# Token pieces that lie together, the inverse stage in place, and the spectral sums moved to GpSimd

### Which function is being tuned?

```python
X = np.fft.rfft(x, axis=1)
F = (filt_r + 1j * filt_i)[None, :, :]
y = np.fft.irfft(X * F, n=x.shape[1], axis=1)

gate = 1.0 / (1.0 + np.exp(-(x @ w_gate)))      # 256 -> 1536
x = gate * (x @ w_val) @ w_out                  # 1536 -> 256

h = x @ w_in                                    # 256 -> 2048
out = (h * (1.0 / (1.0 + np.exp(-1.702 * h)))) @ w_out2
```

### What does the change do?

The host orders the tokens so that each of the eight pieces of `x_dram` is one stretch of memory (`time_maps`, `x_rows`). The cross products no longer go in place: ScalarE writes the swapped halves to PSUM banks of `pre`, and VectorE writes the cross products to SBUF (`crossed`). GpSimd makes the foreground's sums (`sum_ready`); VectorE still makes those of the background. Stage C follows three steps behind B instead of two, and its outputs are written over the spectrum that B has read (`b_main`, `b_tail`) and no longer over `w1_raw`. The pieces of the spectrum, of the filters and of the C stores are cut otherwise, the early C stores take 16 rows instead of 12, and the loads of weights 1 and 2 are issued ahead of the remaining C stores, that of 3 ahead of the wait for them. ScalarE waits for the C stores before it writes the tokens of tile 1, which lie over `b_main`.

```diff
 GAP1, GAP2 = 10, 6
-BC_PIECES = [(0, 2), (2, 4), (4, 8), (8, 12), (12, 16), (16, 20), (20, 24)]
-C_PIECES = [(0, 4), (4, 8), (8, 12), (12, 16), (16, 20), (20, 22), (22, 24)]
-EARLY = 12
+BC_PIECES = [(0, 2), (2, 4), (4, 6), (6, 10), (10, 14), (14, 18), (18, 20), (20, 24)]
+C_PIECES = [(0, 6), (6, 10), (10, 14), (14, 18), (18, 22), (22, 24)]
+MAIN = 18
+EARLY = 16
+C_LAG = 3
...
 TOKENS = BATCH * SEQ
...
     slot = (u * N1 + v) * H2 + w
-    row, i = slot // NH, slot % NH
+    n = NH // X_PIECES
+    piece, row, i = slot // (2 * ROWS * n), slot // n % (2 * ROWS), slot % n
+    i = piece * n + i
     n1, n2 = row // ROWS * NH + i, row % ROWS
...
     order = order.transpose(0, 2, 1).reshape(N2, -1)
...
         fft_work = at("fft_work", [W1_COLS])
-        place[0] = w1_place
-        c_fg = at("c_fg", [W1_COLS])
         place[0] = w2_place
...
         place[0] = mlp_place
-        filt_fg = at("filt_fg", [2, 20, DIM])
+        filt_fg = at("filt_fg", [2, MAIN, DIM])
+        b_tail = at("b_tail", [K2 - MAIN, DIM])
         place[0] = bg_place
-        b_fg = at("b_fg", [K2, DIM])
+        b_main = at("b_main", [MAIN, DIM])
         place[0] = bg_place
...
         place[0] = bg_place
...
-        last_filt = fft_work[:, W1_COLS - 8 * DIM:W1_COLS].rearrange("p (f k c) -> p f k c", f=2, k=4)
+        filt_18 = fft_work[:, 3 * FF1 + FF1 // 3:4 * FF1].rearrange("p (f k c) -> p f k c", f=2, k=2)
+        filt_20 = fft_work[:, W1_COLS - 8 * DIM:W1_COLS].rearrange("p (f k c) -> p f k c", f=2, k=4)
...
-            return filt_fg[:, :, k0:k1, :] if k0 < 20 else last_filt[:, :, k0 - 20:k1 - 20, :]
+            if k0 < MAIN:
+                return filt_fg[:, :, k0:k1, :]
+            return filt_18 if k0 == 18 and k1 == 20 else filt_20[:, :, k0 - 20:k1 - 20, :]
+
+        def spectrum(k0, k1):
+
+            return b_main[:, k0:k1, :] if k0 < MAIN else b_tail[:, k0 - MAIN:k1 - MAIN, :]
...
             if j < BC_CHUNKS:
...
         def b_in(j):
-            return b_fg[:, 2 * j:2 * j + 2, :] if j < BC_CHUNKS else b_bg[:, j % 2, :, :]
+            return spectrum(2 * j, 2 * j + 2) if j < BC_CHUNKS else b_bg[:, j % 2, :, :]
         def swap(j):
+            return pair(pre[:, j % 3, :]) if j < BC_CHUNKS else swap_bg[:, :, :]
+
+        def crossed(j):
             return spare(*((0, 0), (0, 1), (2, 1))[j % 3]) if j < BC_CHUNKS else swap_bg[:, :, :]
...
-        c_main = c_fg[:, 0:4 * FF1].rearrange("p (m n) -> p m n", m=4)[:, :, FF1 // 3:FF1]
-        c_rest = c_fg[:, W1_COLS - 8 * DIM:W1_COLS]
-
-        def c_part(k0, k1):
-
-            if k0 < 16:
-                m, k = k0 // 4, k0 % 4
-                return c_main[:, m, k * DIM:(k + k1 - k0) * DIM].rearrange("p (k c) -> p k c", c=DIM)
-            return c_rest[:, (k0 - 16) * DIM:(k1 - 16) * DIM].rearrange("p (k c) -> p k c", c=DIM)
-
         def c_out(j):
-            return c_part(2 * j, 2 * j + 2) if j < BC_CHUNKS else c_bg[:, :, :]
-
-        def pair(ap):
-
-            return ap.rearrange("p (n c) -> p n c", n=2)
+            return spectrum(2 * j, 2 * j + 2) if j < BC_CHUNKS else c_bg[:, :, :]
...
             return (x1h, x1l) if t == 1 else (xh, xl)
...
-        x_rows = x_in.rearrange("g p w (b c) -> (g p w) b c", b=BATCH).rearrange("(p s) b c -> p s b c", s=NH)
+        x_rows = x_in.rearrange("g p w (b c) -> (g p w) b c", b=BATCH).rearrange("(p r s) b c -> p r s b c", p=X_PIECES, s=NH // X_PIECES)
...
                 sp.dma_start(x_fg[0:2 * ROWS, p * n:(p + 1) * n, :, :],
-                             x_rows[:, p * n:(p + 1) * n, :, :]).then_inc(x_loaded[p], 16)
+                             x_rows[p, :, :, :, :]).then_inc(x_loaded[p], 16)
...
                 k0, k1 = BC_PIECES[p]
...
                     sp.dma_start(c_dram[0, 0:EARLY, r * K2 + k0:r * K2 + k1, :],
-                                 c_part(k0, k1)[r * M1:r * M1 + EARLY, :, :]).then_inc(c0_stored, 16)
+                                 spectrum(k0, k1)[r * M1:r * M1 + EARLY, :, :]).then_inc(c0_stored, 16)
...
                 for r in range(2):
-                    part = slice(r * M1 + EARLY, (r + 1) * M1)
-                    sp.dma_start(c_dram[0, EARLY:M1, r * K2:r * K2 + 16, :]
-                                 .rearrange("n (m k) c -> n m (k c)", m=4),
-                                 c_main[part, :, :]).then_inc(c_stored, 16)
-                    sp.dma_start(c_dram[0, EARLY:M1, r * K2 + 16:(r + 1) * K2, :].rearrange("n k c -> n (k c)"),
-                                 c_rest[part, :]).then_inc(c_stored, 16)
+                    for k0, k1 in ((0, MAIN), (MAIN, K2)):
+                        sp.dma_start(c_dram[0, EARLY:M1, r * K2 + k0:r * K2 + k1, :],
+                                     spectrum(k0, k1)[r * M1 + EARLY:(r + 1) * M1, :, :]).then_inc(c_stored, 16)
...
                 if t:
...
             load_d(0)
-            load_w1(1)
+            for u in (1, 2):
+                load_w1(u)
             store_c_rest()
+            load_w1(3)
             sp.wait_ge(c_stored, 64)
-            load_w1(2)
             load_d(1)
-            for u in range(3, W1_UNITS):
+            for u in (4, 5):
                 load_w1(u)
...
             store_a1(0, 2 * GAP1)
...
         def _(pool):
+            for j in range(BC_CHUNKS):
+                pool.wait_ge(direct_ready, j + 1)
+                pool.wait_ge(cross_ready, 2 * (j + 1))
+                nc.gpsimd.tensor_tensor(prod(j), prod(j), crossed(j), ALU.add).then_inc(sum_ready, 1)
             out_tiles = out.rearrange("(k p) n -> p k n", p=P)
...
                 pool.wait_ge(out_ready, t + 1)
...
-                back = 2 if j < BC_CHUNKS else 0
-                if j - back - 1 >= 0:
-                    act.wait_ge(prod_ready, j - back)
+                if 3 <= j < BC_CHUNKS:
+                    act.wait_ge(cross_ready, 2 * (j - 2))
+                if j > BC_CHUNKS:
+                    act.wait_ge(prod_ready, j - BC_CHUNKS)
+                if j == 0:
+                    act.wait_ge(a_evac, A_CHUNKS + GAP1)
                 act.wait_ge(b_done, j + 1)
...
                     nc.scalar.copy(flat(swap(j)[h * M1:(h + 1) * M1, :, :]),
...
                 evac_a(a)
-            for j in range(BC_CHUNKS + 2):
+            for j in range(BC_CHUNKS + C_LAG):
                 if j < BC_CHUNKS:
...
                     high_of_w1(0)
-                if j >= 2:
-                    evac_c(j - 2)
+                if j >= C_LAG:
+                    evac_c(j - C_LAG)
             for k in range(KD):
...
             def cross(j):
+                if 3 <= j < BC_CHUNKS:
+                    dve.wait_ge(sum_ready, j - 2)
                 for i in range(2):
-                    nc.vector.scalar_tensor_tensor(swap(j)[:, i, :], swap(j)[:, i, :],
+                    nc.vector.scalar_tensor_tensor(crossed(j)[:, i, :], swap(j)[:, i, :],
                                                    swap_sign[:, k2_of(j) + i:k2_of(j) + i + 1],
...
                                                    op1=ALU.mult).then_inc(cross_ready, 1)
...
             def low_of_w1(u):
+                if u == 0:
+                    dve.wait_ge(sum_ready, BC_CHUNKS)
                 dve.wait_ge(w1h_ready, 2 * (u + 1))
...
                     nc.vector.tensor_tensor(dst, src, high.bitcast(F32), ALU.subtract).then_inc(w1_ready, 1)
...
                 direct(j)
-                if j:
-                    add(j - 1)
                 cross(j)
-            add(BC_CHUNKS - 1)
             low_of_w1(0)
...
                 late_evac_a(a)
...
                     pe.wait_ge(a_evac, A_CHUNKS + GAP1)
+                    pe.wait_ge(cross_ready, 2 * BC_CHUNKS)
                 if late >= 3:
...
                 i = 2 * (a % A_CHUNKS)
...
             def stage_c(j):
-                pe.wait_ge(prod_ready, j + 1)
+                if j < BC_CHUNKS:
+                    pe.wait_ge(sum_ready, j + 1)
+                else:
+                    pe.wait_ge(prod_ready, j + 1 - BC_CHUNKS)
                 if j < BC_CHUNKS:
...
                         pe.wait_ge(a_evac, A_CHUNKS + GAP1)
...
                 stage_a(a)
-            for j in range(BC_CHUNKS + 2):
+            for j in range(BC_CHUNKS + C_LAG):
                 if j < BC_CHUNKS:
                     stage_b(j)
-                if j >= 2:
-                    stage_c(j - 2)
+                if j >= C_LAG:
+                    stage_c(j - C_LAG)
             for a in range(A_CHUNKS + GAP1, 2 * A_CHUNKS):
...
             for k in range(KD):
```

More of the change, by code:

```diff
@@ L234, in spectral_mlp, with pair @@
         mat_d = mats[0:2 * SLOTS, 3, :]
+        def pair(ap):
+            return ap.rearrange("p (n c) -> p n c", n=2)
         def a_bank(a):
@@ L315, in spectral_mlp @@
         b_done, swap_ready, direct_ready = sem("b_done"), sem("swap_ready"), sem("direct_ready")
-        cross_ready, prod_ready = sem("cross_ready"), sem("prod_ready")
+        cross_ready, prod_ready, sum_ready = sem("cross_ready"), sem("prod_ready"), sem("sum_ready")
```

(6 more changed lines are left out.)

### What did one profiled run look like?

One profiled execution on the slowest core, in us unless ns is written; L12 is line 12 of the kernel. 1 busy time (PEld: TensorE's weight loads), 2 busy tenths in 40 slices (PEclk: granted clock), 3 DMA queues, 4 the chain that ended last, 5 costly groups with the idle time before them and its releaser, 6 DMA issues.

```text
span 1238.0 us, 13669 instructions
## 1 busy us (share of the span) xinstructions
PE 1207.0 (97%) x5358; PEld 981.9 (79%) x5358; DVE 698.6 (56%) x1167; ACT 319.0 (26%) x518; POOL 9.0 (1%) x16
## 2 busy tenths in 40 slices
PE   6879999999999999999999999999999999999998
PEld 2247888888888877888888988888888888889887
DVE  0565576646646655665654654654654664664665
ACT  3642332212212233232221221221221221221221
POOL 0000000000000000000000000000000000000000
PEclk9999999999999999999999999999999999999999
DMA  9958200100200043032200100000000010000000
GB/s 246 381 164 285 97 1 1 37 1 1 74 18 1 27 119 93 1 94 69 47 17 1 23 16 1 20 17 1 18 23 1 1 33 1 1 8 10 1 17 15
DMA packets 33611, 61.24 MB, mean 49 GB/s; under 512 B 2652, under 2 KB 22076, under 8 KB 32164
## 3 DMA queue, kind: packets, MB, share of 16 engines
q1 hardware_dynamic: 31596, 53.95, 14.6%
q0 software_dynamic: 1664, 6.16, 1.2%
q10 hardware_dynamic: 288, 0.27, 0.1%
HBM read 41.63 MB, written 18.74 MB: 49 GB/s over the span
## 4 chain that ended last, share of the span: by engine, by line
PE 92%; DMA 5%; SPq 1%; DVE 1%; ACT 1%; issue 1%; POOL 0%; DVEq 0%; ACTq 0%
PE pre L785 17%; PE pre L787 17%; PE pre L786 17%; PE acc L785 12%; PE acc L787 12%; PE acc L786 12%; PE fft L760 2%; DMA x_fg<-x_dram 2%; DMA c_scratch<-c_fg 1%; PE fft L735 1%; PE fft L748 1%; DMA filt_fg<-filt_dram 1%; PE pre L748 0%; DMA w_raw<-w_dram 0%; DMA a_scratch<-a_fg 0%
## 5 line engine op out<-in xcount | busy, mean ns | idle before, releaser
L670 DVE TENSOR_TENSOR gated<-sig,pre 128x512 f32<-128x512 f32 (+1 forms) x336 | 227.1, 676 | 412.5 <-PE pre L787 256.6
L549 ACT ACTIVATE sig<-pre 128x512 f32<-128x512 f32 (+1 forms) x336 | 198.3, 590 | 794.9 <-PE pre L787 785.9
L677 DVE TENSOR_TENSOR gl<-gated,gh 128x512 fp32r<-128x512 f32 (+1 forms) x336 | 228.9, 681 | 11.6
L785 PE MATMUL pre<-xh,w1h 128*128 128x512 f32 (+1 forms) x528 | 204.0, 386 | 5.2 <-DVE w1l L635 3.8
L787 PE MATMUL pre<-xh,w1l 128*128 128x512 f32 (+1 forms) x528 | 203.9, 386 | 0.0
L786 PE MATMUL pre<-xl,w1h 128*128 128x512 f32 (+1 forms) x528 | 203.7, 386 | 0.0
L675 DVE CAST gh<-gated 128x512 fp32r<-128x512 f32 (+1 forms) x336 | 141.8, 422 | 35.8 <-DVE gated L670 1.8
L785 PE MATMUL acc<-gh,w2h 128*128 128x512 f32 (+1 forms) x384 | 150.5, 392 | 0.0
L787 PE MATMUL acc<-gh,w2l 128*128 128x512 f32 (+1 forms) x384 | 148.0, 385 | 0.0
L785 PE MATMUL pre<-yh,w2h 128*128 128x512 f32 (+1 forms) x384 | 148.0, 385 | 0.0
L786 PE MATMUL acc<-gl,w2h 128*128 128x512 f32 (+1 forms) x384 | 147.9, 385 | 0.0
(11 more groups left out here) (70 smaller groups left out, 893.4 us busy)
## 6 DMA issues: line engine op xcount, KB each, us to landing
x_fg<-x_dram SPq DMA_DIRECT2D x8, 768.0 KB, 16.0
filt_bg<-filt_dram SPq DMA_DIRECT2D x12, 512.0 KB, 4.0
out_dram<-y_sb POOLq DMA_DIRECT2D x10, 512.0 KB, 3.1
filt_fg<-filt_dram SPq DMA_DIRECT2D x4, 1024.0 KB, 12.3
w_raw<-w_dram SPq DMA_DIRECT2D x4, 1024.0 KB, 7.9
d_in<-c_scratch SPq DMA_DIRECT2D x12, 288.0 KB, 4.2
a_scratch<-a_fg SPq DMA_DIRECT2D x16, 192.0 KB, 11.8
w_raw<-w_dram SPq DMA_DIRECT2D x6, 512.0 KB, 6.9
```

The source lines that it names most:

```text
L549: nc.scalar.activation(sig[:, n % 2, 0:w], pre[:, bank, 0:w], ACT.Sigmoid, scale=scale).then_inc(sig_ready, 1)
L670: nc.vector.tensor_tensor(gated[:, n % 2, 0:w], sig[:, n % 2, 0:w], pre[:, other, 0:w], ALU.mult).then_inc(gated_ready, 1)
L677: nc.vector.tensor_tensor(gl[:, n % RING, 0:w], gated[:, n % 2, 0:w], gh[:, n % RING, 0:w].bitcast(F32), ALU.subtract).then_inc(split_read ...
L785: nc.tensor.matmul(dst, wh, h, start=start, stop=False)
```

### What were the times without the change?

| | |
|---|---|
| median of 3 runs | 1239.71 us (1237.7 to 1240.21) |
| the profiled execution | 1239.81 us, span 1238.0 us |
| busy in the span: PE / DVE / ACT / POOL | 97% / 56% / 26% / 1% |
| PE busy by slice of 31 us | 0.6, 0.8, 0.7, 0.9 and then 0.9 or more |
| granted TensorE clock | 1.00, but 0.91 from 100 to 120 us |
| chain that ended last | PE 92%, DMA 5% |
| x_fg<-x_dram | 8 issues of 768 KB |

### What was predicted before the run?

The prediction left the last 1,130 us of back-to-back matmuls unchanged and took VectorE to bound the spectral loop ahead. Token load 6, loop 5 and weights 2 make 13 us off 1239.7, so 1227 us, range 1218 to 1237.

### What happened to the run time?

Change in run time: -0.31%.

The changed kernel takes 1234.92 us (median of 7 runs, 1233.62 to 1236.38) against 1239.71 us before (7 runs beside them, 1237.70 to 1240.86). The ratio is 0.9969, with a 95% interval of 0.9958 to 0.998. Run again beside the later experiments it gave 0.9953 (0.9935 to 0.9971). So it is 4 to 6 us faster, where 13 were forecast. The profiled execution took 1235.3 us, with a span of 1233.5.

The account below looks back on a forecast made before the run.

Parts of the forecast that it names:

- the term for the token load: Token load before the transform: contiguous reads at 370 to 400 GB/s take 16 to 17 us instead of 25; 6 us counted.
- The loop: Spectral loop of 12 steps: 12 x 0.48 = 5.7 us less, minus 1 for the longer drain, leaving 5 us.
- The new step: One spectral loop step after the change: about 1.85 us, with GpSimd's guessed 1.0 to 1.6 us hidden.
- The account of the old step: Spectral loop before: VectorE's products and sum add to 2.33 us per step, 28 us over 12 steps, so VectorE bounds it.
- The weights: Weight loads: units 1 and 2 no longer wait for the C stores; 2 to 3 us return, 2 counted.
- The mechanism feared for the other side: Spectral loop: GpSimd's sum takes over 3 us or holds up VectorE; about 1246 us with pitch not the cause; slower 0.07.

### Why the direction was right and the size wrong

The main cause of the measured gain is the shorter B to C loop (swapped halves in PSUM, a third step of lag, outputs in place, sums on GpSimd and new pieces, taken together): the last C output is copied at 70.5 us instead of 73.0, the stores and the first tile behind it follow, and the wait of 2.79 us for the low half of weight unit 2, with the low clock behind that wait, goes away. With the order of the weight loads and the 16 early rows both undone, and the loop kept, the kernel took 1234.4 us, beside 1234.1 for the full change and 1239.0 before; with the 16 rows alone put into the kernel before, it took 1238.6 us. The forecast of 1227 us missed by 8 us, of which the term for the token load makes 6, though its range (1218 to 1237) holds 1234.9.

- **Token load, forecast 6 us, measured none.** The step that failed was to take the 64 KB pitch of the reads for the cause of 250 GB/s. With the pieces contiguous the load runs at 245 GB/s and lands at 29.6 instead of 29.4 us. Spread over 128 partitions instead of 96 it ran at 425 GB/s and landed at 21.3 us. This is the largest term that was wrong. The filters that I compared with differ from the tokens in pitch and in partitions, and I looked at the pitch only. What is shown is that at 96 partitions the pitch makes no difference; whether a pitch of 64 KB would hold a load over 128 partitions below 425 GB/s was not run. Nor would the 6 us have reached the end: of the 8.3 us that the load over 128 partitions gained, the last C kept 4.9 and the end 3.2, in one execution.
- **The loop, forecast 5 us, measured 2.5.** The new step was right in mechanism and nearly in size: in the chain it is 1.72 us, two copies of 0.56 and one of 0.58 on ScalarE (forecast 1.85), and GpSimd's 1.27 us is hidden. The account of the old step was not. It added the durations of VectorE's four operations to 2.33 us and concluded that VectorE bounds the loop and that the sum on it is the price. But the direct product and the sum take up 0.60 us each from start to start, where each is shown as 0.68 us long, and the two cross products 0.79 together, so a step of them is 2.0 us, and the 2.37 us that a step really took came from VectorE's wait of some 0.7 us in every second step for the swapped halves from ScalarE. With all of the new loop but the sums, which were put back on VectorE, the step is 1.98 us: the sums are worth 0.26 us of the 0.65, and it was luck that the sum of the durations came near the old step. The forecast also left out the start. B of the fourth chunk waits for its piece of the spectrum until 47.92 us, the first C stands behind it in TensorE's order, both then run at the lower clock, and VectorE waits 3.3 us for that C before it can reuse a buffer. The direct product of the fourth chunk starts at 51.36 us, where it started at 49.38. So the loop lost 2 us before it ran at the new pace. The new cut of the pieces bears on it: before, the fourth chunk was in the third piece of the spectrum, for which B waited until 44.09 us; now it is in the fourth. What the cut costs or gives was not run alone. One profile is not the last word on the 2.5 us: from the landing of the tokens to the last C, five executions with the whole new loop and the same token load took 39.5 to 40.9 us, and two with the old one 43.4 and 43.6. With the sums put back on VectorE it was 41.8 us, and the kernel took 1236.3 us, which is not clear of the noise.
- **The weights, forecast 2 us from the new order, measured none from it.** With only the order undone the kernel took 1232.9 us. The 4.7 us between unit 1 and the second tile (19.80 us before, 15.13 after) are the wait of 2.79 us and the low clock behind it, and they were gained through the loop. That a gain of about the forecast size came at the weights was luck: not the order made it, but stores that ended sooner because the loop did.
- **The clock, not in the sum.** The forecast took each us of the loop as a us of the end. In the profile the loop's 2.5 us are spent by 90.6 us: stage D takes 3.57 us instead of 2.87, and from the first product to the first use of unit 1 it takes 8.51 us instead of 6.74, together 2.5 us, with a granted clock of 0.50 from 80 to 86 us. With three matmuls in TensorE's idle time there, the clock stayed at 1.00, that stretch took 6.76 us, and the kernel took 1230.9 us, 3 to 4 us less than the change alone (1234.1 and 1234.9 us). By the Trainium skill, TensorE: Matmul & The Clock Gate, section "What's actually happening", the gate knows a half and a full level and follows how busy TensorE has been; the slices of 0.50 and 1.00 here agree. So the changed kernel loses some 3 us there. That the kernel before loses less is not shown: its profile, which has the full clock up to 101 us, is one execution; in 28 others the mean granted clock was 0.991 to 0.997, in eleven of the changed kernel 0.993 to 0.996, and the kernel before with 16 early rows had 0.52 from 81 to 88 us. Nor were the matmuls tried in it. The clock is a loss that the sum had left out, but how much of the 8 us missed is due to it stays open.

The mechanism feared for the other side, a GpSimd sum that takes 3 us or slows VectorE at the memory, did not occur (1.27 us, and 475 ns for a cross product that took 478).

### What carries over to other kernels?

Before a slow transfer is put down to its addresses, compare it with a fast one in every respect, the number of partitions first: here 96 against 128 was worth 245 against 425 GB/s, and at 96 the pitch nothing. Do not take the sum of an engine's durations for its pace: read the distance from one start to the next, and whether the engine waits between them. When a stage ahead of a TensorE-bound stretch is shortened, read the granted clock behind it, in more than one execution; a few unused matmuls in the idle gaps that remained gave some 3 us here. Follow the order of a queue from the moment of its first late load: the new pace of a loop counts only from the step at which it can hold it.

### What did the runs show of the hardware that was not expected?

- 8.4 MB over 128 partitions landed sooner than 6.3 MB over 96 partitions, by 8.3 us.
- The stores of C from 48 partitions instead of 52 took 13.77 us instead of 14.72, about in proportion to their bytes, and landed no sooner (93.0 against 92.9 us).
- VectorE's operations on 128x512 in an unbroken row start 0.60 us apart, where the profile shows each as 0.68 us long.
- Of ten runs of the kernel with the sums on VectorE, the mean granted clock went from 0.992 to 0.996 and the time from 1239.2 to 1232.8 us; the seven runs of the changed kernel do not show this order. With the gaps around stage D filled, four runs had 0.998 to 1.000 and lay within 1.2 us.
- GpSimd's sum of 128x512 took 1.27 us beside a VectorE that kept its pace.
